# Expert loads gated on a stored row, and a reordered start and middle of the expert blocks, in an attention and two-layer mixture kernel

**Profiler page.** The page is one execution under the profiler, slowest core; times in us unless marked ns, Lnnn a source line. Parts: engine busy times, 40 slices in busy tenths (PEclk is TensorE's granted clock), DMA queues, the critical chain, the costliest instruction groups (busy, mean ns, idle before and its releaser), DMA issues.

```text
span 443.8 us, 9217 instructions
## 1 busy us (share of the span) xinstructions
PE 410.7 (93%) x2844; PEld 349.7 (79%) x2848; DVE 368.2 (83%) x547; ACT 328.9 (74%) x556; POOL 115.8 (26%) x151
## 2 busy tenths in 40 slices
PE   8899999778999999998999956999999999999991
PEld 4788888637979998887998833888889988888891
DVE  7899998688878887886888769799898898998870
ACT  1776677337878888887888405699988988999860
POOL 4000000012333333332333201234333443433330
PEclk9999999989999999999999978899999999999997
DMA  8997983618810057772110068685767865010000
GB/s 314 291 347 278 311 309 118 206 48 298 303 41 28 27 169 239 240 251 83 33 41 19 19 173 288 183 304 210 285 216 269 271 222 172 12 40 29 23 18 5
DMA packets 40227, 74.69 MB, mean 168 GB/s; under 512 B 8804, under 2 KB 27582, under 8 KB 40208
## 3 DMA queue, kind: packets, MB, share of 16 engines
q1 hardware_dynamic: 34560, 64.86, 43.0%
q0 software_dynamic: 4096, 9.55, 6.6%
q10 hardware_dynamic: 1552, 0.05, 0.2%
HBM read 69.25 MB, written 8.36 MB: 175 GB/s over the span
## 4 chain that ended last, share of the span: by engine, by line
PE 66%; DVE 16%; DMA 7%; issue 4%; ACT 3%; POOL 1%; ACTq 0%; POOLq 0%; DVEq 0%
PE bank L886 17%; PE bank L858 16%; PE bank L893 8%; PE bank L871 8%; PE bank L845 5%; DMA x_rows<-yrow,sidx 5%; PE bank L676 3%; DVE A L1006 2%; PE bank L823 2%; PE bank L837 2%; DVE K L980 2%; DMA out_dram<-yrow,sidx 2%; DVE pre L975 1%; DVE Q L980 1%; DVE suf L973 1%
## 5 line engine op out<-in xcount | busy, mean ns | idle before, releaser
L1182 DVE TENSOR_TENSOR w_parts<-w1s,w_parts 128x1536 fp32r<-128x1536 f32 x60 | 105.4, 1760 | 23.6 <-ACT w_parts L593 23.6
L1190 DVE TENSOR_TENSOR w_parts<-w2s,w_parts 128x768 fp32r<-128x768 f32 x120 | 107.1, 952 | 3.6 <-ACT w_parts L600 3.6
L886 PE MATMUL bank<-w_parts,hT_hi 128*128 128x384 f32 x480 | 103.9, 347 | 0.4 <-ACT hT_hi L630 0.4
L593 ACT ACTIVATE w_parts<-w1s 128x1536 fp32r x60 | 88.7, 1481 | 17.9 <-SPq L350 9.3
L858 PE MATMUL bank<-w_parts,xT_hi 128*128 128x512 f32 x360 | 97.3, 400 | 1.3 <-ACT xT_hi L607 1.3
L600 ACT ACTIVATE w_parts<-w2s 128x768 fp32r x120 | 94.1, 835 | 0.0
L886 PEld LDWEIGHTS bank<-w_parts,hT_hi 128*128 128x128 f32 x480 | 81.0, 188 | 3.6 <-issue 0.9
L858 PEld LDWEIGHTS bank<-w_parts,xT_hi 128*128 128x128 f32 x360 | 67.0, 191 | 13.9 <-DVE w_parts L1182 1.1
L1227 DVE TENSOR_TENSOR hT_lo<-bank,hT_hi 128x512 fp32r<-128x512 f32 x60 | 41.3, 688 | 20.6 <-ACT hT_hi L630 20.6
L630 ACT ACTIVATE hT_hi<-bank 128x512 fp32r<-128x512 f32 x60 | 35.8, 596 | 26.9 <-PE bank L845 26.6
L871 PE MATMUL bank<-w_parts,xT_lo 128*128 128x512 f32 x180 | 55.7, 418 | 0.0
(11 more groups left out here) (159 smaller groups left out, 492.2 us busy)
## 6 DMA issues: line engine op xcount, KB each, us to landing
w1s<-in_moe_w_dram SPq DMA_DIRECT2D x13, 1536.0 KB, 6.8
w2s<-in_moe_w_dram SPq DMA_DIRECT2D x13, 1536.0 KB, 6.8
rkt<-in_rk_dram SPq DMA_DIRECT2D x8, 768.0 KB, 6.3
w1s<-in_moe_w_dram SPq DMA_DIRECT2D x6, 768.0 KB, 8.2
w2s<-in_moe_w_dram SPq DMA_DIRECT2D x6, 768.0 KB, 7.9
wt<-in_w_dram SPq DMA_DIRECT2D x8, 416.0 KB, 4.7
vt<-in_v_dram SPq DMA_DIRECT2D x8, 288.0 KB, 4.9
x_rows<-out_rows SPq DMA_DIRECT2D x1, 1152.0 KB, 7.3
```

The source lines that it names most:

```text
L593: nc.scalar.activation(w1c[:, HI, :, cols], w1s[:, bass.ds(s, 1), :, cols].rearrange("p a k n -> p (a k) n"), ACT.Copy).then_inc(w1_hi[m], 1)
L886: nc.tensor.matmul(y_ps[:, 0:DM], hT[HI][:, q, :], w2c[:, z, q, :], start=(q == 0 and z == HI), stop=False)
L1182: nc.vector.tensor_tensor(w1c[:, LO, :, cols], w1s[:, bass.ds(s, 1), :, cols].rearrange("p a k n -> p (a k) n"), w1c[:, HI, :, cols].bitca ...
L1190: nc.vector.tensor_tensor(w2c[:, LO, ks, :].rearrange("p k n -> p (k n)"), w2s[:, bass.ds(s, 1), ks, :].rearrange("p a k n -> p (a k n)"), ...
```

**Timings so far.**

| what | value |
|---|---|
| time before, median of 3 runs | 442.56 us (440.99 to 443.27) |
| the profiled execution's own time | 445.61 us |
| its span in the profile | 443.8 us |
| mean granted TensorE clock | 0.974 |
| TensorE busy | 410.7 us (93%) |
| VectorE busy | 368.2 us (83%) |
| ScalarE busy | 328.9 us (74%) |
| GpSimd busy | 115.8 us (26%) |
| share of TensorE in the chain that ended last | 66% |

**Computes.**

```python
def _attn_ref(r, k, v, w, u):            # B=2, H=8, S=768, D=48
    ...
    for t in range(S):
        kt, vt, rt, wt = (k[:, :, t], v[:, :, t], r[:, :, t], w[:, :, t])
        cur = np.einsum('bhd,bhe->bhde', u[None] * kt, vt)
        y[:, :, t] = np.einsum('bhd,bhde->bhe', rt, state + cur)
        state = wt[:, :, :, None] * state + np.einsum('bhd,bhe->bhde', kt, vt)
    ...

def _moe_ref(x, modality_id, w_gate, modality_bias, w1, w2):   # N=1536, D=384, E=8, F=1024
    ...
    logits = x @ w_gate + modality_bias[modality_id]
    e_idx = np.argmax(logits, axis=1)
    ...
    for e in range(E):
        mask = e_idx == e
        ...
        h = np.maximum(x[mask] @ w1[e], 0.0)
        out[mask] = gate_w[mask, None] * (h @ w2[e])
    ...

def _moe2_ref(x, w_gate, w1, w2, capacity):   # top-1 again, no bias, at most capacity=384 rows an expert
    ...
    h = np.maximum(np.einsum('ecd,edf->ecf', disp, w1), 0.0)
    y = np.einsum('ecf,efd->ecd', h, w2)
    ...

def reference(**kwargs):
    ...
    x = np.ascontiguousarray(attn_out.transpose(0, 2, 1, 3)).reshape(B * S, H * D)
    x = _moe_ref(x=x, **moe_kwargs)
    return _moe2_ref(x=x, **moe2_kwargs)
```

**Change tried.**

- SyncE's load of expert 3 waits until two gathers of m = 0 have landed (before: one), the load of expert 4 also until the first scatter has landed, and expert 9's until two gathers of m = 1 have landed (before: one).
- A new semaphore `row_free` counts blocks whose scatter indices were set; this happens after the scatter of the block before has landed. Expert loads 4 to 15 also wait for it to reach the slot's last block.
- ScalarE and VectorE convert x of the first block ahead of a part of the weights. In each block ScalarE writes the first half of w1's high part in two instructions, two thirds before and one third after the first half of h's high part; VectorE computes the low part of h's first half ahead of w1's.
- TensorE transposes the first block's rows before the gate matmuls, which come next. The dummy matmuls there go from 14 and 3 to 8, 8 and 2, those of the rank step from 10 to 12, and 2 and 6 are new around the placing of the last block's logits.
- VectorE's sum over the exponentials moves ahead of the rank step.

```diff
@@ -219,6 +219,7 @@
         tok_ready = [sem(f"tok_ready{m}") for m in range(2)]
         gidx_set = [sem(f"gidx_set{m}") for m in range(2)]
         sidx_set = [sem(f"sidx_set{m}") for m in range(2)]
+        row_free = [sem(f"row_free{m}") for m in range(2)]
         x_in = [sem(f"x_in{m}") for m in range(2)]
         rows_in = sem("rows_in")
         xt_filled = [sem(f"xt_filled{m}") for m in range(2)]
@@ -351,7 +352,7 @@
 
             for n in range(NSLOT - 1):
                 relay(n)
-            sp.wait_ge(x_in[0], 16)
+            sp.wait_ge(x_in[0], 32)
             load_expert(sp, NSLOT - 1)
             for n in range(NSLOT, 2 * E):
 
@@ -363,10 +364,14 @@
                 blocks = sp.value_load(ctl[mo][0:1, CUM, eo + 1:eo + 2], min_val=1, max_val=NBLK + 1)
                 sp.wait_ge(w2_lo[mo], blocks * W2C)
 
+                sp.wait_ge(row_free[mo], blocks)
+
+                if n == NSLOT:
+                    sp.wait_ge(y_stored[0], 16)
                 if n == E:
                     sp.wait_ge(lg2_loaded, 16)
                 if n == E + 1:
-                    sp.wait_ge(x_in[1], 16)
+                    sp.wait_ge(x_in[1], 32)
                 load_expert(sp, n)
             relay(2 * E - 1)
 
@@ -411,6 +416,7 @@
             for m in range(2):
                 pool.sem_inc(y_ready[m], 1)
                 pool.sem_inc(w2_lo[m], W2C)
+                pool.sem_inc(row_free[m], 1)
 
             zero = pool.alloc_register("nought")
             bound = pool.alloc_register("last_token")
@@ -587,12 +594,15 @@
                     return (act.value_load(ctl[m][0:1, WAIT, bass.ds(b, 1)], min_val=1, max_val=2 * E + 1),
                             act.value_load(ctl[m][0:1, SLOT, bass.ds(b, 1)], min_val=0, max_val=NSLOT - 1))
 
+                def w1_rows(s, f, rows):
+
+                    cols = slice(f * FH, (f + 1) * FH)
+                    return nc.scalar.activation(w1c[:, HI, rows, cols],
+                                                w1s[:, bass.ds(s, 1), rows, cols].rearrange("p a k n -> p (a k) n"), ACT.Copy)
+
                 def w1_high(s, f):
 
-                    cols = slice(f * FH, (f + 1) * FH)
-                    nc.scalar.activation(w1c[:, HI, :, cols],
-                                         w1s[:, bass.ds(s, 1), :, cols].rearrange("p a k n -> p (a k) n"), ACT.Copy
-                                         ).then_inc(w1_hi[m], 1)
+                    w1_rows(s, f, slice(0, KD)).then_inc(w1_hi[m], 1)
 
                 def w2_high(s, chunks):
                     for c in chunks:
@@ -611,11 +621,11 @@
                 act.wait_ge(experts_in, need)
                 w1_high(s, 0)
                 w1_high(s, 1)
+                x_high(1)
                 w2_high(s, range(0, W2C // 2))
                 blocks = act.value_load(ctl[m][0:1, CUM, E:E + 1], min_val=2, max_val=NBLK + 1)
                 count = act.value_load(ctl[m][0:1, CUM, E + 1:E + 2], min_val=1, max_val=NBLK)
                 last = act.value_load(ctl[m][0:1, CUM, E + 2:E + 3], min_val=1, max_val=NBLK - 1)
-                x_high(1)
                 w2_high(s, range(W2C // 2, W2C))
                 act.wait_ge(gates_ready[m], 1)
 
@@ -638,8 +648,10 @@
                     positive(b, 0)
                     if more:
                         act.wait_ge(experts_in, need)
-                        w1_high(s, 0)
+                        w1_rows(s, 0, slice(0, KD - 1))
                     h_high(b, 0)
+                    if more:
+                        w1_rows(s, 0, slice(KD - 1, KD)).then_inc(w1_hi[m], 1)
                     positive(b, 1)
                     x_high(b + 2)
                     h_high(b, 1)
@@ -795,7 +807,7 @@
                                            oh[:, t:t + 1, :].to_broadcast([P, NT - t, E]),
                                            start=False, stop=(t == NT - 1))
                 ins.then_inc(rank_filled[m], 1)
-                for _ in range(10):
+                for _ in range(12):
                     keep_warm(h_ps[0][:])
 
                 for t in range(NT):
@@ -806,17 +818,6 @@
                         ins = nc.tensor.matmul(tab_ps[:, 0:NTAB], in_slot[:, t, :], of_token[:, t, z, :],
                                                start=(t == 0 and z == 0), stop=(t == NT - 1 and z == 1))
                 ins.then_inc(tab_filled[m], 1)
-
-                for _ in range(14):
-                    keep_warm(h_ps[0][:])
-
-                pe.wait_ge(gate_split[m], 1)
-                for t in range(NT):
-                    ins = nc.tensor.matmul(gate_ps, in_slot[:, t, :], of_gate[:, t].rearrange("p a b -> p (a b)"),
-                                           start=(t == 0), stop=(t == NT - 1))
-                ins.then_inc(gate_filled[m], 1)
-                for _ in range(3):
-                    keep_warm(h_ps[0][:])
 
                 def x_transposes():
                     for q in range(KD):
@@ -896,12 +897,23 @@
                             ins.then_inc(y_half[m], 1)
                     ins.then_inc(y_filled[m], 1)
 
+                for _ in range(8):
+                    keep_warm(h_ps[0][:])
                 pe.wait_ge(ctl_ready[m], 1)
                 blocks = pe.value_load(ctl[m][0:1, CUM, E:E + 1], min_val=2, max_val=NBLK + 1)
                 count = pe.value_load(ctl[m][0:1, CUM, E + 1:E + 2], min_val=1, max_val=NBLK)
                 last = pe.value_load(ctl[m][0:1, CUM, E + 2:E + 3], min_val=1, max_val=NBLK - 1)
+                for _ in range(8):
+                    keep_warm(h_ps[0][:])
                 pe.wait_ge(x_in[m], 16)
                 x_transposes()
+                pe.wait_ge(gate_split[m], 1)
+                for t in range(NT):
+                    ins = nc.tensor.matmul(gate_ps, in_slot[:, t, :], of_gate[:, t].rearrange("p a b -> p (a b)"),
+                                           start=(t == 0), stop=(t == NT - 1))
+                ins.then_inc(gate_filled[m], 1)
+                for _ in range(2):
+                    keep_warm(h_ps[0][:])
                 if m == 0:
                     block_of(0, False)
                 with pe.Fori(1 - m, blocks - 1) as b:
@@ -909,11 +921,15 @@
                 if m == 0:
                     results_t(count)
                     logits_2(count)
+                    for _ in range(2):
+                        keep_warm(h_ps[0][:])
                     pe.wait_ge(last_picked, 1)
                     pe.wait_ge(last_split, 1)
                     for t in range(NT):
                         ins = nc.tensor.matmul(placed_ps[:, t, :], in_slot[:, t, :], lg_parts[:], start=True, stop=True)
                     ins.then_inc(last_placed, 1)
+                    for _ in range(6):
+                        keep_warm(h_ps[0][:])
 
         @block.vector
         def _(dve):
@@ -1099,6 +1115,8 @@
                 nc.vector.tensor_tensor(oh[:, 0:NT, :], over_t(e_less[:]), over_e(em), ALU.is_equal
                                         ).then_inc(oh_ready[m], 1)
                 nc.vector.tensor_tensor(lg[:], lg[:], over_e(mx), ALU.subtract).then_inc(exp_in[m], 1)
+                dve.wait_ge(exp_done[m], 1)
+                nc.vector.tensor_reduce(gate, eq[:], AX.X, ALU.add)
                 dve.wait_ge(rank_filled[m], 1)
 
 
@@ -1144,8 +1162,6 @@
                                                ).then_inc(ctl_ready[m], 1)
 
 
-                dve.wait_ge(exp_done[m], 1)
-                step(nc.vector.tensor_reduce(gate, eq[:], AX.X, ALU.add))
                 step(nc.vector.tensor_scalar_add(gate, gate, 1e-9))
                 step(nc.vector.reciprocal(gate, gate))
                 if m == 1:
@@ -1204,29 +1220,33 @@
                 w1_low(s, 0, 0)
                 blocks = dve.value_load(ctl[m][0:1, CUM, E:E + 1], min_val=2, max_val=NBLK + 1)
                 last = dve.value_load(ctl[m][0:1, CUM, E + 2:E + 3], min_val=1, max_val=NBLK - 1)
+                x_low(1)
                 w1_low(s, 0, 1)
                 count = dve.value_load(ctl[m][0:1, CUM, E + 1:E + 2], min_val=1, max_val=NBLK)
                 gates_out()
-                x_low(1)
                 w2_low(s, 0)
 
                 def logits_row(n):
 
                     dve.wait_ge(lg2_filled, n)
                     nc.vector.tensor_copy(yrow[:, DM:DL], lg_ps[:, 0:E]).then_inc(lg2_ready, 1)
+
+                def h_low(b, f):
+
+                    dve.wait_ge(ht_hi[m], 2 * b + f + 1)
+                    nc.vector.tensor_tensor(hT[LO][:, 4 * f:4 * f + 4, :].rearrange("p k n -> p (k n)"), ht_ps[f][:],
+                                            hT[HI][:, 4 * f:4 * f + 4, :].rearrange("p k n -> p (k n)").bitcast(F32),
+                                            ALU.subtract).then_inc(ht_ready[m], 1)
 
                 def block_of(b, tail, more):
                     if more:
                         s = slot_of(b + 1)
                     if tail:
                         logits_row(b)
+                    h_low(b, 0)
                     if more:
```

(6 more changed lines are left out.)

**Estimate beforehand.** The prediction took TensorE as the limit in steady blocks, with gains only at the two routing tails and store waits. Terms -2.4, -1.6, -3.0, -0.4 and +0.8 us sum to -6.6 us: 436.0 us, range 431.8 to 440.6 us.

**Outcome.** The edit saved 0.64% of the run time.

| kernel | median | ratio to the kernel before, 95% interval |
|---|---|---|
| before | 443.54 us (440.84 to 446.23, 20 runs) | |
| after | 440.89 us (439.20 to 443.62, 20 runs) | 0.9936 (0.9916 to 0.9955) |

The change makes the kernel faster by 0.6%, about 2.8 us (2.0 to 3.7 us); 6.6 us were forecast. The two profiled executions differ by 3.9 us in span (443.8 and 439.9 us), so they show a little more than the typical gain.

What follows compares the result with a forecast made beforehand.

Steps and rivals of the forecast that it cites:

- The second mixture's start gives 3.0 us: Start of m = 1: x converted ahead of w2 and first six matmuls perhaps warm (2.92 to 1.4 us), counted -3.0 us.
- the rank step 0.4 us: Rank step in the second mixture's start: a warmer clock there, counted as -0.4 us.
- A load held back until a row is free spares the stores, 1.6 us: Blocks waiting for a store: the row gate protects the store under way, though w2 meets the next; counted -1.6 us.
- The first mixture's start gives 2.4 us: Start of m = 0: second gather about 3 us instead of 5.72, off the chain, block 0 earlier; counted -2.4 us.
- The split of w1 gives nearly nothing in the steady blocks: Steady blocks: TensorE is the limit, so splitting w1's high half and VectorE's new order give nearly nothing.
- Expert 9's later load costs 0.8 us: Second mixture: expert 9's load issues about 5 us later; if late for its block, 1 to 2 us lost, counted +0.8 us.
- The strongest way to the other side: Second mixture's postponed loads arrive late at several experts, about 446 us; slower by over 0.5% had chance 0.04.

**Why the prediction was wrong.**

**Main cause.** The kernel got faster by about 2.8 us (ratio 0.9936, 0.9916 to 0.9955) because the second mixture's first block starts earlier and at the full clock. Its transposes of x stood behind gate matmuls that waited for VectorE's gates, and now stand ahead of them; its first matmuls start 3.44 us after expert 8 is in and not 5.56 us. From ScalarE's first piece of expert 8's weights to that block's y it took 17.47 us before and 14.84 us after, 2.63 us of the 3.9 us between the two profiled spans. The first mixture's start has 1.2 us more. The changed starts alone took 0.9944 (0.9917 to 0.9970) of the kernel before, the gate on the row and the split of w1 alone 1.0014 (0.9985 to 1.0043).

The forecast was 436.0 us (431.8 to 440.6 us), a gain of 6.6 us; 440.9 us were measured, 2.8 us less than the kernel before. The forecast counted from 442.6 us, and twenty executions gave 443.5 us, so 1.0 us of the distance is the base's; the gain is under half of the forecast all the same. Its terms one by one:

1. *The second mixture's start gives 3.0 us and the rank step 0.4 us.* Right in place and near in size: 2.6 us. Both mechanisms are real. With all of the new order but without the dummy matmuls ahead of block 0 the stretch took 15.98 us, so the order, the split of w1 included, gives 1.5 us and the clock 1.1 us. The block's first six matmuls show it: 2.92 us in the timeline of the kernel before, 1.65 us after, 2.93 us without the dummies. Of the rank step nothing is to be seen: expert 8's load is issued right after the first mixture ends, ScalarE has it 16.37 and 16.35 us behind that mixture's last y, and now only that arrival counts.

2. *A load held back until a row is free spares the stores, 1.6 us.* This step failed. ScalarE waited 6.4 us in four pieces for the scatter's indices before, and 6.4 us in four pieces after. What the late stores add to the first mixture's 13 steps (from one block's y to the next), over 13 undisturbed ones, was 4.3 us before (two thirds of the 6.4 us, as the prediction read it) and 4.2 us after; in other profiles it was 2.5 to 3.5 us with the gate and 2.0 us without it. Without the gate the full change took 0.9914 (0.9879 to 0.9949) of the kernel before, no worse than with it.

The prediction said that a load lasts longer than a block and that its w2 part would meet the next store, and yet put a gain on the sum. The loads' 6.8 us and the period of 10.7 us, both in the traces of before, were enough to see it: w1 goes out once the store before has landed and takes 6.6 to 6.8 us, and the next store is issued 8.0 and 6.4 us after it, just where w2 goes out (w2 at 124.45 us and the store at 125.58 us, then 169.74 and 169.59 us). The store takes 6.1 to 6.3 us there. It was overlooked too that a load may follow the load before and not the gate: the third store, at 192.13 us, met a w1 issued at 192.36 us.

The Trainium skill, "DMA: Bandwidth & Descriptors", section "Issuing engines are not separate DMA queues", says that DMAs started by different engines run on the same 16 DMA engines and interleave. By that a store has to share the engines with a load beside it. The trace agrees where the two are issued close together: before, four of the 14 stores of the first mixture were issued within 1.3 us of a load and took 5.9 to 7.8 us, against a median of 3.9 us; after, four within 1.1 us of one took 6.1 to 6.9 us, against 2.7 us. Others that met a load hardly suffered: issued 3.0 us behind one a store took 3.9 us before, issued 1.4 us ahead of the next one it took 2.5 us; issued 3.8 us behind one it took 3.1 us after. Without the gate two that were issued 2.6 and 2.7 us behind a load took 4.4 and 4.6 us. So it matters where in a load a store falls, and the gate moved the loads and left the bad pairs together; no run moved a load alone to show it.

```profile
DMA to landing us min/median/max: 2.5/3.9/7.8
DMA to landing us min/median/max: 2.7/2.7/6.9
```

These are the 14 stores before and after. The fall of the median isn't the gate's: it is there without the gate too, and goes with VectorE's order (last section).

3. *The first mixture's start gives 2.4 us.* Mis-sized: 1.2 us (1.54 us less the 0.33 us with which the attention already ended earlier). The second gather left the chain and took 3.1 us instead of 5.7 us, as said: TensorE had waited 1.1 us for it before and not at all after. But that block 0 starts earlier was worth nothing. Its first matmuls began at 100.37 us before and at 98.88 us after, and the relu of h at 102.75 and 102.71 us. The relu waits in program order behind ScalarE's work on w2, behind VectorE's gates and behind ScalarE's register reads, and none of these came earlier: the copies of w2 ended at 101.79 us before and 101.84 us after, the gates at 101.20 and 101.60 us. (Before, the matmuls that the relu needs ended at 102.71 us as well; after, at 101.23 us, and ScalarE wasn't there yet.) Where 1.2 us of ScalarE's copies were taken out of the same place in the second mixture, the relu came 7.48 us after the first piece of w1, as with them: there the gates, which end within 0.15 us of those copies, held it as long. Neither was moved alone in the first mixture.

4. *The split of w1 gives nearly nothing in the steady blocks.* In the second mixture yes (9.71 us a block, against 9.70 us). In the first it costs 0.05 us a block: 10.66 us with w1 in one piece and 10.72 us with the split, some 0.6 us over its 13 steps, which grew from 142.97 to 143.57 us. (The 13 steps of single profiles scatter by more than that; the undisturbed step doesn't.) It gives about 0.4 us back at the second start, once that start is the new one (14.84 us against 15.23 us), so that w1 in one piece took 0.9956 (0.9928 to 0.9983), the same within the interval.

5. *Expert 9's later load costs 0.8 us.* It cost nothing. The load was issued at 276.34 us where it had been at 271.62 us, and ScalarE never waited for it. The strongest way to the other side, late loads all through the second mixture, didn't come about for the same reason: its blocks went on at 9.71 us.

The sum by the traces, in the order of time: -1.2, +0.6, -2.6 and -0.3 us (the later blocks of the second mixture, where one step of 10.22 us was followed by 9.64 us before and one of 10.24 us by 9.30 us after), with 0.3 us of the attention: 3.9 us. The typical gain of 2.8 us is smaller; single profiles of the first mixture's 13 steps with the same gate and split differ by up to 1.75 us, which is as much as the stores' term was meant to give.

**What to carry to other kernels.**

A gate that lets one transfer finish before a big one starts only helps if no later part of the big one starts with the next small one: write down the durations and the period first. Here 6.7 us and 6.7 us of load stand against a store every 10.7 us, so no load fits between two stores, but a store issued 2.6 to 3.8 us behind a load took 3.1 to 4.6 us and one issued within 1.1 us of its start mostly 5.5 to 7 us. What to place is the start of each part; no kernel here was run with the w2 part placed so. Starting the first matmuls earlier is worth what the first reader of their result can use; look at what that engine still has ahead of it in program order, its waits and register reads included, before the gain is counted. Two of them can end together, and then neither alone shows as the limit. Where a kernel restarts TensorE after a pause, look at order and clock separately: here they gave 1.5 and 1.1 us.

**What the runs showed of the hardware that I had not expected.**

- The same run of dummy matmuls can take twice as long in another execution: behind the second mixture's token table, seven of them took 3.05 us at a granted clock of 0.54 in the profile of the full change and 1.67 us at 1.00 in that of the change without the gate. Here a pause behind them took that up; by an estimate from these two numbers, needed work standing there would have come 1.4 us later.
- The two register reads of ScalarE ahead of a block, with the waits between, took 1.25 us (from 276.13 to 277.38 us), more than twice the relu (0.60 us) that they held up.
- GpSimd's instruction that issues a store took 2.25 us in nine of 14 blocks before and 1.03 us in all of them after, which is why a store with no load near landed after 3.9 us and then after 2.7 us. Before, VectorE's low part of w1 (1.76 us) lay beside it; with VectorE's new order it starts behind it. With the former order put back and the gate kept, it took 2.3 us again in most blocks; without the gate and with the new order 1.03 us. No engine waited for these stores, and the next block's gather now lies beside that work and takes 1.85 us to issue instead of 1.05 us. That VectorE's work is what lengthens them is read from the timelines and has no run of its own. First the kernel before, then the kernel after:

```profile
216.22 1.76 DVE L1182 TENSOR_TENSOR w_parts<-w1s,w_parts 128x1536 fp32r<-128x1536 f32 x1 [0.46 <-ACT w_parts L593]
216.63 2.25 POOL L469 DMA_INDIRECT x_rows<-yrow,sidx  x1 [6.79 <-DVE yrow L1216]
...
219.85 1.05 POOL L430 DMA_INDIRECT xrow<-x_rows,gidx  x1 [0.78 <-POOL gidx L445]
```

```profile
215.53 1.02 POOL L476 DMA_INDIRECT x_rows<-yrow,sidx  x1 [6.55 <-DVE yrow L1232]
...
216.82 1.76 DVE L1198 TENSOR_TENSOR w_parts<-w1s,w_parts 128x1536 fp32r<-128x1536 f32 x1
...
217.65 1.85 POOL L436 DMA_INDIRECT xrow<-x_rows,gidx  x1 [0.78 <-POOL gidx L451]
```
